# Raw blocks of the second MLP matrix are stored where their low parts go, loaded earlier, with four split ahead of the first nonlinearity

### What is the reference?

```python
# 1. attention, 2 batches x 8 heads, S = 768, D = 64, masked by hash buckets of q and k
q_bucket = bits(q @ proj > 0); k_bucket = bits(k @ proj > 0)
scores = where(q_bucket == k_bucket, scale * q @ k.T, -1e9)
x = softmax(scores) @ v                     # then laid out as 1536 tokens x 512

# 2. a gated MLP with a rational nonlinearity, w_in 512 x 2048, w_out 2048 x 512
h = x @ w_in
P = a[0] + a[1] * h + a[2] * h**2 + a[3] * h**3
Q = 1.0 + abs(b[0]) * abs(h) + abs(b[1]) * h**2
x2 = (P / (Q + 1e-06)) @ w_out

# 3. top-1 mixture of 8 experts, w1 512 x 1024, w2 1024 x 512 each
e = argmax(x2 @ w_gate)
out = softmax_top(x2 @ w_gate) * sigmoid(x2 @ w_output_gate)[e] * (relu(x2 @ w1[e]) @ w2[e])
```

### Which lines change?

The raw blocks of `w_out` get a tensor of their own, `wout_raw`, sixteen blocks in one, which lies at the same addresses as `wout_lo`: `lo_of_wout` writes each block over its raw one. Each block has its own semaphore, so no load waits for a split. Blocks 10 to 15 and then 0 to 5 are loaded between the two last heads in SyncE's order, 6 and 7 once the last piece of `w_in` is split, 8 and 9 between the store of the last head's inverse sums and their load. ScalarE makes the high part of block 0 ahead of its last copy of the attention, those of blocks 1 to 3 behind it, and the others one a step; VectorE makes the low parts of blocks 0 to 3 ahead of its first MLP step, and the others one a step. `TAIL` is 12. The eviction of the last head (`step(PAIRS, 2)`) and `x_hi(PAIRS - 1, 0)` stand behind the first `from_hidden` on ScalarE. VectorE's wait for `attended` is gone.

```diff
@@ -94,7 +94,6 @@
                 x_raw = [sb(f"x_raw{i}", [P, HALF]) for i in range(2)]
                 x_st = [sb(f"x_st{i}", [P, BLOCKS, 2, P], F32R) for i in range(2)]
                 scale_row = sb("scale_row", [P, S])
-                row_inv = sb("row_inv", [P, STEPS])
                 k_cross = [sb(f"k_cross{i}", [P, S], F32R) for i in range(2)]
                 v_raw = [sb(f"v_raw{i}", [P, QT, D]) for i in range(2)]
                 probs = [sb(f"probs{i}", [P, S]) for i in range(2)]
@@ -116,17 +115,21 @@
                 tri = sb("tri", [P, P])
                 ones_row = sb("ones_row", [1, P])
                 ab_row = sb("ab_row", [1, 8])
-                abs_tmp = sb("abs_tmp", [P, 2])
+                row_inv = sb("row_inv", [P, STEPS])
             with ExitStack() as stage_b:
                 sb = sbuf(stage_b)
                 wout_hi = sb("wout_hi", [P, NF, DM], F32R)
-                wout_lo = sb("wout_lo", [P, NF, DM], F32R)
-                den_b = [sb(f"den_b{i}", [P, GN]) for i in range(2)]
-                inv_b = [sb(f"inv_b{i}", [P, GN]) for i in range(2)]
-                num_b = [sb(f"num_b{i}", [P, GN]) for i in range(4)]
+                first_b = [sb(name, [P, GN]) for name in ("den_b0", "inv_b0", "num_b0")]
+                den_b = [first_b[0], sb("den_b1", [P, GN])]
+                inv_b = [first_b[1], sb("inv_b1", [P, GN])]
+                num_b = [first_b[2]] + [sb(f"num_b{i}", [P, GN]) for i in range(1, 4)]
                 g_hi = [sb(f"g_hi{i}", [P, GN], F32R) for i in range(4)]
                 g_lo = [sb(f"g_lo{i}", [P, GN], F32R) for i in range(2)]
-                x2_sb = [sb(f"x2_sb{i}", [P, DM]) for i in range(GT)]
+                x2_sb = [sb(f"x2_sb{i}", [P, DM]) for i in range(GT - 1)]
+                with ExitStack() as same_place:
+                    wout_raw = sbuf(same_place)("wout_raw", [P, NF, DM])
+                wout_lo = sb("wout_lo", [P, NF, DM], F32R)
+                x2_sb += [sb(f"x2_sb{GT - 1}", [P, DM])]
                 x2T = [sb("x2T", [P, CD, P])]
         with ExitStack() as stage_c:
             sb = sbuf(stage_c)
@@ -210,7 +213,7 @@
             "scored", "maxed", "scaled", "biased", "exped", "summed", "inverted", "p_turned", "pT_lo_half",
             "pT_hi_half", "attended", "x_hi_made", "x_lo_made"))
 
-        wout_in = [sem(f"wout_in{i}") for i in range(GT)]
+        wout_in = [sem(f"wout_in{i}") for i in range(NF)]
         (wout_hi_made, wout_lo_made, gates_in, h_made, abs_h_made, num1, num2, num3, ln_made,
          r0_made, dr_made, nr_made, g_made, g_hi_made, g_lo_made, down_made, acc_made, x2_act, x2_dve, x2_turned,
          x2T_made, logit_ps, logit_made) = map(sem, (
@@ -246,7 +249,8 @@
         x2_rows = x2_dram.rearrange("(b p j) d -> b j p d", b=NB, p=P)
         W2C = NE // CD
         PIECES = NF
-        TAIL = 10
+        TAIL = 12
+        AHEAD = 4
         SPARE = 4096
 
         block = ctx.enter_context(nc.Block())
@@ -365,7 +369,8 @@
                     place_hi(par)
 
             def load_wout(f):
-                sp.dma_start(x2_sb[f % GT][:], wout_rows[f]).then_inc(wout_in[f % GT], 16)
+
+                sp.dma_start(wout_raw[:, f, :], wout_rows[f]).then_inc(wout_in[f], 16)
 
             for par in range(2):
                 attention_head(0, par, m0=par)
@@ -376,19 +381,28 @@
                 attention_head(PAIRS - 2, par, more_qk=False)
             for par in range(2):
                 attention_head(PAIRS - 1, par, more=False)
-            for f in range(GT):
+                if par == 0:
+                    for f in range(10, NF):
+                        load_wout(f)
+                    for signal in (mask_in, hi_in):
+                        sp.wait_ge(signal[1], 64 * PAIRS)
+                    sp.wait_ge(qk_parts, 2 * HEADS)
+                    sp.wait_ge(masked, HEADS)
+                    for f in range(0, 6):
+                        load_wout(f)
+            sp.wait_ge(win_lo_made, PIECES)
+            for f in range(6, 8):
                 load_wout(f)
             sp.wait_ge(inverted, HEADS)
             store_inverse(1)
             sp.wait_ge(inv_out, 16 * HEADS)
+            for f in range(8, 10):
+                load_wout(f)
             sp.wait_ge(x_scaled, HEADS - 1)
             load_scale(1)
             for par in range(2):
                 sp.wait_ge(x_lo_made, START + HEADS - 1 + par)
                 place_x(PAIRS - 1, par)
-            for f in range(GT, NF):
-                sp.wait_ge(wout_lo_made, f - GT + 1)
-                load_wout(f)
 
             def store_x2(g):
                 for m in range(GT):
@@ -843,10 +857,17 @@
                     step(i, c)
             for c in range(STEPS):
                 step(PAIRS - 1, c)
+
+            def hi_of_wout(f):
+
+                act.wait_ge(wout_in[f], 16)
+                act.activation(wout_hi[:, f, :], wout_raw[:, f, :], ACT.Copy).then_inc(wout_hi_made, 1)
+
+            act.wait_ge(scored, QT * HEADS)
+            hi_of_wout(0)
             step(PAIRS, 0)
-            x_hi(PAIRS - 1, 0)
-            step(PAIRS, 2)
-
+            for f in range(1, AHEAD):
+                hi_of_wout(f)
 
             def from_hidden(g, f):
                 n = NF * g + f
@@ -863,11 +884,6 @@
                 act.activation(den_b[f % 2][:], inv_b[f % 2][:], ACT.Ln, bias=coef[:, 6:7]).then_inc(ln_made, 1)
                 act.wait_ge(ln_made, n + 1)
                 act.activation(den_b[f % 2][:], den_b[f % 2][:], ACT.Exp, scale=-1.0).then_inc(r0_made, 1)
-
-            def hi_of_wout(f):
-
-                act.wait_ge(wout_in[f % GT], 16 * (f // GT + 1))
-                act.activation(wout_hi[:, f, :], x2_sb[f % GT][:], ACT.Copy).then_inc(wout_hi_made, 1)
 
             def hi_of_g(g, f):
                 n = NF * g + f
@@ -899,13 +915,16 @@
                     first_inverse(*((g, f - 1) if f >= 1 else (g - 1, NF - 1)))
                 from_hidden(g, f)
                 if first:
+                    if f == 0:
+                        step(PAIRS, 2)
+                        x_hi(PAIRS - 1, 0)
                     if f == 1:
                         x_hi(PAIRS - 1, 1)
-                    if f == 4:
+                    if f + AHEAD == 9:
                         for par in range(2):
                             act.wait_ge(x_out[par], 16 * START + 32 * PAIRS)
-                    for b in range(NF * f // TAIL, NF * (f + 1) // TAIL):
-                        hi_of_wout(b)
+                    if f + AHEAD < NF:
+                        hi_of_wout(f + AHEAD)
                 if not first and f in (5, 7, 9):
                     copy_logits(g - 1, (f - 5) // 2)
 
@@ -1100,7 +1119,6 @@
                 step(PAIRS - 1, c)
             step(PAIRS, 0)
             step(PAIRS, 1)
-            dve.wait_ge(attended, BLOCKS * HEADS)
 
 
             def from_hidden(g, f):
@@ -1132,7 +1150,7 @@
             def lo_of_wout(f):
 
                 dve.wait_ge(wout_hi_made, f + 1)
-                dve.tensor_tensor(wout_lo[:, f, :], x2_sb[f % GT][:], wout_hi[:, f, :].bitcast(F32),
+                dve.tensor_tensor(wout_lo[:, f, :], wout_raw[:, f, :], wout_hi[:, f, :].bitcast(F32),
                                   ALU.subtract).then_inc(wout_lo_made, 1)
 
             def copy_outputs(g):
@@ -1154,12 +1172,13 @@
                 if f == 2 and not first:
                     copy_outputs(g - 1)
                 from_hidden(g, f)
-                if first:
-                    for b in range(NF * f // TAIL, NF * (f + 1) // TAIL):
-                        lo_of_wout(b)
+                if first and f + AHEAD < NF:
+                    lo_of_wout(f + AHEAD)
                 if not first and f in (4, 6, 8):
                     copy_turned(g - 1, (f - 4) // 2)
 
+            for f in range(AHEAD):
+                lo_of_wout(f)
             for f in range(TAIL):
                 mlp_step(0, f, first=True)
             with dve.Fori(0, GROUPS - 1) as g:
```

### What did one profiled run look like?

One profiled execution on the slowest core, in us unless ns is written; L12 is line 12 of the kernel. 1 busy time (PEld: TensorE's weight loads), 2 busy tenths in 40 slices (PEclk: granted clock), 3 DMA queues, 4 the chain that ended last, 5 costly groups with the idle time before them and its releaser, 6 DMA issues.

```text
span 820.9 us, 16572 instructions
## 1 busy us (share of the span) xinstructions
PE 785.3 (96%) x5050; PEld 678.1 (83%) x5050; DVE 662.0 (81%) x1101; ACT 589.6 (72%) x1046; POOL 347.6 (42%) x319
## 2 busy tenths in 40 slices
PE   8999999999998799999999999996999999999995
PEld 6888888888887688999899999976788888888884
DVE  5777777777785899788877878767899999999982
ACT  5666766767666688776676777642799988988973
POOL 5365565564643213222222222211356765565452
PEclk9999999999999999999999999997899999999999
DMA  5666786786644320100010010044782113516930
GB/s 128 141 149 159 164 180 145 174 179 146 157 98 117 109 77 2 39 1 0 0 38 0 0 38 0 1 142 165 273 288 80 38 51 111 170 45 213 373 124 1
DMA packets 75236, 88.64 MB, mean 108 GB/s; under 512 B 34355, under 2 KB 51459, under 8 KB 75204
## 3 DMA queue, kind: packets, MB, share of 16 engines
q1 hardware_dynamic: 72004, 80.11, 35.6%
q0 software_dynamic: 3040, 8.13, 3.0%
q10 hardware_dynamic: 160, 0.00, 0.0%
HBM read 108.82 MB, written 8.18 MB: 143 GB/s over the span
## 4 chain that ended last, share of the span: by engine, by line
PE 85%; DVE 7%; ACT 2%; issue 2%; DMA 2%; POOL 1%; DVEq 0%; SPq 0%; POOLq 0%; ACTq 0%
PE ps_s L583 14%; PE ps_t L751 13%; PE ps_s L728 13%; PE ps_t L601 9%; PE ps_o L510 9%; PE ps_t L496 7%; PE ps_o L601 4%; PE ps_s L481 4%; PE ps_s L483 3%; PE ps_s L737 2%; PE ps_p L459 2%; PE ps_p L466 1%; DVE mask_st L1014 1%; PE ps_o L715 1%; PE ps_p L642 1%
## 5 line engine op out<-in xcount | busy, mean ns | idle before, releaser
L1460 POOL TENSOR_TENSOR g_lo<-num_b,g_hi 128x384 fp32r<-128x384 f32 x64 | 65.8, 1028 | 217.3 <-ACT g_hi L875 128.1
L583 PE MATMUL ps_s<-xT,win_hi 128*128 (+1 forms) x512 | 133.0, 340 | 0.0
L1019 DVE TENSOR_REDUCE row_max<-ps_s 128x1 f32<-128x768 f32 x96 | 91.0, 948 | 44.9 <-PE ps_s L483 44.8
L1296 DVE TENSOR_TENSOR w_lo<-w_raw,w_hi 128x1024 fp32r<-128x1024 f32 x76 | 124.9, 1701 | 2.3 <-ACT w_hi L930 0.6
L795 ACT ACTIVATE probs<-ps_s,exp_bias,exp_scale 128x768 f32<-128x768 f32 x96 | 95.4, 993 | 9.1 <-DVE exp_bias L1031 8.9
L583 PEld LDWEIGHTS ps_s<-xT,win_hi 128*128 128x128 f32 x512 | 92.7, 189 | 3.8 <-issue 0.3
L801 ACT ACTIVATE probsT<-ps_t 128x384 f32<-128x384 f32 x96 | 47.3, 492 | 60.4 <-PE ps_t L496 60.4
L583 PE MATMUL ps_s<-xT,win_lo 128*128 (+1 forms) x256 | 86.2, 337 | 0.0
L496 PE MATMUL ps_t<-ident,probs 128*128 128x128 f32 x576 | 80.3, 276 | 0.9 <-DVE probsT L1045 0.9
L510 PE MATMUL ps_o<-probsT,v_raw 128*64 128x128 f32 x1152 | 76.3, 277 | 1.9 <-DVE probsT L1045 1.9
L930 ACT ACTIVATE w_hi<-w_raw 128x1024 fp32r<-128x1024 f32 x76 | 76.5, 1062 | 0.8 <-DMA w_raw<-in_moe_w_dram 0.6
(11 more groups left out here) (210 smaller groups left out, 1959.6 us busy)
## 6 DMA issues: line engine op xcount, KB each, us to landing
w_raw<-in_moe_w_dram SPq DMA_DIRECT2D x152, 512.0 KB
xT<-x_st SPq DMA_DIRECT2D x32, 192.0 KB, 3.7
scale_row<-row_inverse_scratch SPq DMA_DIRECT2D x32, 191.8 KB, 3.7
win_raw<-in_moe_w_in_dram SPq DMA_DIRECT2D x16, 256.0 KB, 3.9
x_sb<-in_moe_w_out_dram SPq DMA_DIRECT2D x16, 256.0 KB, 2.8
qk_raw<-in_q_dram SPq DMA_DIRECT2D x16, 192.0 KB, 3.2
qk_raw<-in_k_dram SPq DMA_DIRECT2D x16, 192.0 KB, 3.8
v_raw<-in_v_dram SPq DMA_DIRECT2D x16, 192.0 KB, 3.3
```

What stands on the lines that cost most here:

```text
L583: mm = pe.matmul(h_bank[f % 4], a[w], xT[:, c, blocks, l, :], start=(c == 0 and n == 0), stop=(c == CD - 1 and n == 2))
L1019: dve.tensor_reduce(row_max[:, c:c + 1], ps_s[c % 2][:, :, 0:HALF], AX.XY, ALU.max).then_inc(maxed, 1)
L1296: dve.tensor_tensor(w1_lo[par][:, c, :], w1_raw[:, c, :], w1_hi[par][:, c, :].bitcast(F32), ALU.subtract).then_inc(w1_lo_made, 1)
```

### How long did it take before?

| what | value |
| --- | --- |
| measured time, median of 3 (lowest to highest) | 823.04 us (821.6 to 823.57) |
| span of the profiled execution | 820.9 us, 16572 instructions |
| PE (TensorE matmul) busy | 785.3 us, 96% of the span |
| PEld (weight load, overlaps PE) busy | 678.1 us, 83% |
| DVE (VectorE) busy | 662.0 us, 81% |
| ACT (ScalarE) busy | 589.6 us, 72% |
| POOL (GpSimd) busy | 347.6 us, 42% |
| mean granted TensorE clock | 0.986 of full speed |
| `x_sb` loads of `w_out` | x16, 256.0 KB each, 2.8 us to landing |

### What did the forecast say?

TensorE was taken to bound an MLP step at 4.18 us; 7.54 us of stops plus 3.4 us of slow clock, 10.9 us, less about 1.5 us remaining, gave 823.04 less about 9.7, so 813.3 us, range 810.5 to 818.

### Did it help?

The edit saved 0.65% of the run time.

The changed kernel takes 817.87 us (median of 4 runs, 815.06 to 818.8), the kernel before 822.73 us in the runs taken beside it (821.6 to 823.57). The ratio is 0.9935 with a 95% interval of 0.9914 to 0.9956: about 4.9 us less, where 9.7 us less was forecast.

A forecast was written before the change was run, and what follows sets the result against it.

The forecast's parts named there:

- TensorE bounds a step at 4.18 us when its inputs are there: MLP's first group: twelve up products take 2.10 us and nine down products 1.39 + 0.69, so 4.18 us a step.
- The three stops and the slow clock behind two of them cost 7.54 + 3.4 = 10.9 us, and that is the ceiling: MLP's first group: TensorE stops of 1.63, 3.97 and 1.94 us plus 3.4 us of slow clock; at most 10.9 us gained.
- The waits for `w_out` loads go away: MLP's first group: twelve blocks are queued before attention ends and none waits for a split; stops of 3.97 and 1.94 us.
- The load behind the stop of 3.97 us had to wait for a split to free its buffer: Second down step: 3.97 us late behind a 3.39 us load of w_out that waited for a split to free its buffer.
- The first down step no longer has its stop of 1.63 us, as its blocks are split: MLP's start: the first down step came 1.63 us late; after the change the first step finds blocks 0 to 3 split.
- About 1.5 us remain: MLP: short waits where the loop begins and for the first g_lo, and a VectorE step close to 4.18 us; about 1.5 us.
- the strongest way to the other side: Last heads: twelve loads delay sums and scales, GpSimd late, x_hi stalls; over 11 us needed, near 826 us; slower: chance 0.03.

### Why the direction was right and the size was not

The forecast was 813.3 us in a range of 810.5 to 818, and 817.87 us were measured. That the time lies in the range, by 0.13 us, is luck and does not bear out the sum: two of the four runs, 818.51 and 818.8 us, lie outside it.

**The main cause.** The change takes the `w_out` loads out of the MLP's first steps, which is worth about 11 us, and gives about 6 us back at the first down step. It puts twelve loads ahead of the second to last attention head's store of inverse softmax sums (the scales of its output) and two ahead of the last head's load of scales, in one queue. GpSimd scaled the last head 10.0 us after the first up product of the MLP, and 5.6 us after it before the change. ScalarE's `x_hi` (the high part of that head's output) waits for that, and behind it in the engines' orders stand the first `g_hi` and `g_lo`, which the first down product needs. TensorE stood still for 3.68 us, and its next down and up steps ran at a low granted clock and took 6.76 us instead of 4.18 us: 3.68 + 2.58 = 6.3 us. With only the two loads moved behind the load of scales the stop was 0.68 us, the clock stayed at 1.00 and the kernel took 814.0 us, not 817.87 us. With the first `g_hi` and `g_lo` moved ahead of the last head's high part and scaling it took 812.53 us, though the scaling was as late as ever, 10.3 us after the first up product.

**Step by step.**

- *TensorE bounds a step at 4.18 us when its inputs are there.* Right. In the changed kernel the steps from 275 to 330 us take 1.39 + 0.69 + 2.10 = 4.18 us without a stop, though VectorE is busy for 4.9 of every 5 us.
- *The three stops and the slow clock behind two of them cost 7.54 + 3.4 = 10.9 us, and that is the ceiling.* Right in size. The MLP stage lasts 295.3 us before, and 285.2 us in the kernel with the first `g_hi` and `g_lo` moved ahead, which has 0.48 + 0.39 = 0.87 us of stops left. 295.3 - 285.2 + 0.87 = 11.0 us.
- *The waits for `w_out` loads go away.* Right, both of them. From the second down step on the changed kernel has no stop in this stretch. The splits ahead are not needed for that: with the splits as before the kernel took 818.99 us, which can't be told from 817.87 us.
- *The load behind the stop of 3.97 us had to wait for a split to free its buffer.* Wrong, and by luck without effect. Block 0 was split by 263.5 us, and the load was issued at 270.35 us, because it stood in SyncE's order behind the copies of the last head's output (`xT`), and these waited for GpSimd's low part of it. The change put the loads ahead of these copies too, so this wait went as well. Only the later load, at 303.32 us, came right behind a split (`wout_lo`, 302.54 us for 0.76 us).
- *The first down step no longer has its stop of 1.63 us, as its blocks are split.* Wrong. The splits were there in time, but the step waits for `g_lo`, and that came later than before.
- *About 1.5 us remain.* This is the term that was mis-sized: 6.3 us remain at one stop. The mechanism had been named, as the strongest way to the other side: the loads hold up the inverse sums and scales, GpSimd is late and ScalarE stalls in `x_hi`. It was priced only as a stall of over 11 us, which it would take to make the kernel slower; for its size below that the sum had no more than a short wait for the first `g_lo`, inside the 1.5 us. The trace before gave the scale: GpSimd's scaling began at 261.36 us and its first `g_lo` ran from 266.60 to 267.6 us, and with no stop `g_lo` had to end near 266 us, when the up products do. A scaling that came some microseconds later could not stay hidden.
- *Which loads.* Of the 4.4 us by which the scaling came later, 1.3 us passed ahead of the last store and 3.2 us between it and the scaling. With six of the twelve early loads moved behind the scales the first part was gone, with the two loads beside the load of scales moved the second. The second part is not a constant: in one execution of each of the six kernels that kept both loads ahead it was 8.8 to 9.1 us in four and 7.2 us in two, against 5.9 us in the kernel before and 5.8 us with the two loads moved.

The chain of the kernel before, where the load with the longest stop behind it was issued:

```profile
267.60 1.43 POOL x_st L1387
...
269.04 0.61 SPq L305
...
270.35 3.39 DMA x_sb<-in_moe_w_out_dram
```

**The clock.** In the 5 us that hold the stop of 3.68 us (265 to 270 us) the granted clock was 0.73 of full speed, in the next 5 us 0.58, a mix of its two levels, 2.4 and 1.2 GHz; the down products came every 0.43 us instead of every 0.23 us. The engine had stood idle before it fell. With 15 extra products filling the wait it stayed at 1.00, the first down product began nearly as late (13.4 us after the first up product, not 14.0 us), and the part of the stage from the first down product on took 273.8 us instead of 276.1 us. So 2.3 us of the loss was clock and not waiting. The kernel times don't confirm it: against the kernel before beside it that kernel's ratio was 0.993, the changed kernel's 0.9935. The Trainium skill, TensorE: Matmul & The Clock Gate, section HAM oscillation — how this bites in real kernels, tells of products that start slow after each wait for a DMA long enough to let the clock fall. The trace agrees: 6.76 us instead of 4.18 us behind the wait for the load of scales.

**The queue.** The last load of scales landed 5.98 us after its issue with 512 KB of `w_out` issued directly ahead of it, and 3.7 us after it with the two loads issued behind it. With the twelve loads ahead, the 3 KB store of the head before took 5.16 us; the next store, with none directly ahead, took 1.56 us. The Trainium skill, DMA: Bandwidth & Descriptors, section Queues, rings and completion order, states that each DMA engine takes the descriptors of a ring in ring order. The trace agrees: with the same two loads issued behind the scales the scaling began 3.2 us sooner. The delay is not the same each time, though: with the two loads ahead the load of scales took 4.2 us in two other executions.

### What carries over to other kernels?

When a prefetch is moved earlier, list what is issued behind it in the same queue, and price each of these for the wait: here a late load of 192 KB that the next step waits for cost more than 4 MB of weights would have that no step needed yet. A delay that was named as a risk gets a price in the sum for its likely size, not only one for the worst case. If the stop that is left can't be removed, look at the clock behind it; here 2.3 of 6.3 us were there.

### What did the runs show of the hardware that was not expected?

- An fp32 product of two 128 x 128 tiles took 0.22 us and stands as two matmuls in the trace (32 products, x64, 7.14 us). An fp32 transpose of the same size took 0.11 us (x6, 0.66 us).
- Not every stop brought the clock down. Behind stops of 1.63 us before and 0.68 us with the two loads moved it stayed at 1.00; behind 1.94, 2.49, 2.67, 3.68 and 3.97 us it fell. A stop of 2.04 or 2.05 us stands near the end of the MLP in every kernel: behind it the down products stayed at full speed in the kernel before and the changed kernel, and in the one with 32 extra products they came every 0.43 us. So the length of the stop alone doesn't decide.
- The landing of the same scale load varied between executions of kernels with the same loads ahead of it: 5.98 us after its issue in the changed kernel, 6.1 us with the first `g_hi` and `g_lo` moved ahead, 5.8 us with 32 extra products, 4.2 us with 15 of them, and 4.19 us with the splits as before. Kernels that depend on it scatter more: the whole range was 3.7 us for the changed kernel, and 0.2 us for the one in which the first block doesn't wait for the scales, over 4 runs each. That one causes the other is likely, but was only argued.
